# A banded attention feeding two expert layers on one core: programs of the attention stage reordered, routing arithmetic rewritten

### What does this kernel compute?

```python
# attention: q, k, v are (4, 8, 768, 64); 4 sink keys and a causal window of 128 keys
scores = scale * np.matmul(q, k.transpose(0, 1, 3, 2))
scores = np.where(is_sink | in_window, scores, -1e9)
a = np.exp(scores - np.max(scores, axis=-1, keepdims=True))
x = np.matmul(a / (np.sum(a, axis=-1, keepdims=True) + 1e-09), v)   # -> rows (3072, 512)
# layer 1: 8 experts, 512 -> 1024 -> 512, one expert for each row
logits = x @ w_gate
expert_idx = np.argmax(logits, axis=1)
gate_w = softmax(logits)[np.arange(N), expert_idx]
for e in range(E):
    out[expert_idx == e] = gate_w[expert_idx == e, None] * (np.maximum(x[expert_idx == e] @ w1[e], 0) @ w2[e])
# layer 2: the same on the rows of layer 1, logits with a bias for each row's modality
```

### Which lines change?

The programs of PE, ACT, DVE and POOL are reordered. On PE, the weighing of a pair's probabilities stands at odd steps, five behind their scores (it was four, at even steps); turning the rows back, the gate product and the rank counts stand later, in steps of their own, and the order of the two `turned` banks follows. On ACT the exponentials of a step stand ahead of the copy of the pair two steps earlier. The routing on DVE works on negated logits; the running bucket counts are added on PE by two small matmuls (`counts`, `starts`), so that ranks come out as places. The payload copy goes to POOL, `xrow` has three buffers, and the walk ends four steps later, with one more rank product and two copies behind it. The diff, cut to its core (the small helpers `keep_out`, `keep_logits` and `gate_sum` hold ACT instructions that stood in `step`):

```diff
-    rsum = sb("rsum", [P, H], F32)
+    rsum = sb("rsum", [P, 2, H], F32)
...
-    xrow = sb("xrow", [P, 2, ROW], F32)
+    xrow = sb("xrow", [P, 3, ROW], F32)
...
-        for s in range(-PAIRS, 7):
+        for s in range(-PAIRS, 11):
...
-        bank = t_ps[(5 * g + [0, 1, 3, 4][k]) % 2][:, :].rearrange("p (h c n) -> p h c n", h=2, c=2)
+        bank = t_ps[(5 * g + [0, 1, 2, 4][k]) % 2][:, :].rearrange("p (h c n) -> p h c n", h=2, c=2)
...
-            bank = t_ps[(5 * g + [0, 1, 3, 4][k]) % 2]
-            if k == 3:
-                if has(b, 4 * g - 1):
-                    pe.wait_ge(x_ready, b * NBLK + g)
-            elif k == 2:
-                pair_out(4 * g + 1, b)
-            elif has(b, 4 * g - 2 + k):
-                pair_out(4 * g - 2 + k, b)
+            bank = t_ps[(5 * g + [0, 1, 2, 4][k]) % 2]
+            if k == 0:
+                if has(b, 4 * (g - 2)):
+                    pe.wait_ge(x_ready, b * NBLK + (g - 1))
+            elif k >= 2:
+                pair_out(4 * g + 2 * (k - 2), b)
+            elif has(b, 4 * g - 1):
+                pair_out(4 * g - 1, b)
...
         def turn_rows(g, b):
             pe.wait_ge(oT_ready, b * NBLK + (g + 1))
-            bank = t_ps[(5 * (g + 1) + 2) % 2]
-            if has(b, 4 * g + 4):
-                pair_out(4 * g + 4, b)
+            bank = t_ps[(5 * (g + 1) + 3) % 2]
+            if has(b, 4 * g + 5):
+                pair_out(4 * g + 5, b)
...
         def gate(g, b):
             pe.wait_ge(oT_ready, b * NBLK + (g + 1))
+            if has(b, 4 * g + 7):
+                pe.wait_ge(sink_ready, b * NBLK + (g + 2))
...
+            if not has(b, 4 * g + 13):
                 pe.wait_ge(probs_ready, B * STEPS)
-            pe.matmul(ranks_ps[:, 0:E], before, onehot[:, :], start=True, stop=True, skip_group_check=True)
-            pe.matmul(ranks_ps[:, E:2 * E], ones, onehot[:, :], start=True, stop=True, skip_group_check=True)\
+            if has(b, 4 * g - 1):
+                pe.wait_ge(pos_ready, b * NBLK + g)
+            pe.matmul(ranks_ps, before, onehot[:, :], start=True, stop=False, skip_group_check=True)
+            pe.matmul(ranks_ps, ones, counts[:, :], start=False, stop=False, skip_group_check=True)
+            pe.matmul(ranks_ps, ones, starts[:, :], start=False, stop=True, skip_group_check=True)\
               .then_inc(rank_ready, 1)
...
                 scores(s, b)
-            if s % 4 == 1 and has(b, s - 6):
-                rank((s - 6) // 4, b)
-            if s % 2 == 0 and has(b, s - 3):
-                weigh(s - 4, b)
+            if s % 4 == 1 and has(b, s - 10):
+                rank((s - 10) // 4, b)
             if has(b, s - 2):
                 turn(s - 2, b)
-            if s % 4 == 3 and has(b, s - 4):
-                turn_rows((s - 4) // 4, b)
-                gate((s - 4) // 4, b)
+            if s % 2 == 1 and has(b, s - 4):
+                weigh(s - 5, b)
+            if s % 4 == 0 and has(b, s - 5):
+                turn_rows((s - 5) // 4, b)
+            if s % 4 == 2 and has(b, s - 7):
+                gate((s - 7) // 4, b)
 
         walk(pe, step)
+
+        pe.wait_ge(pos_ready, TILES)
+        pe.matmul(ranks_ps, ones, counts[:, :], start=True, stop=False, skip_group_check=True)
+        pe.matmul(ranks_ps, ones, starts[:, :], start=False, stop=True, skip_group_check=True).then_inc(rank_ready, 1)
...
         def step(s, b):
+            if has(b, s):
+                exps(s, b)
             if has(b, s - 2):
                 out_T(s - 2, b)
-            if has(b, s):
-                exps(s, b)
-            if s % 4 == 2 and has(b, s - 3):
-                g = (s - 3) // 4
-                act.wait_ge(out_ready, b * NBLK + (g + 1))
-                if has(b, 4 * g - 1):
-                    act.wait_ge(logits_ready, b * NBLK + g)
-                nc.scalar.copy(oT[:, :, :].rearrange("p k n -> p (k n)"), o_ps[:, :]).then_inc(oT_ready, 1)
-            if s % 4 == 1 and has(b, s + 3):
-                round_q((s + 3) // 4, b)
+            if s % 4 == 3 and has(b, s - 4):
+                keep_out((s - 4) // 4, b)
+            if s % 4 == 0 and has(b, s + 4):
+                round_q((s + 4) // 4, b)
             if s % 2 == 1 and has(b, s + 3):
                 round_k(s + 3, b)
+            if s % 4 == 2 and has(b, s - 7):
+                keep_logits((s - 7) // 4, b)
+            if s % 4 == 1 and has(b, s - 10):
+                gate_sum((s - 10) // 4, b)
...
         def normalise(g, b):
-            if has(b, 4 * (g - 2)):
-
-                dve.wait_ge(scattered[g % 2], b * 16 * (NBLK // 2) + 16 * (g // 2))
-            tile = b * NBLK + g
-            nc.vector.tensor_copy(xrow[:, g % 2, D:ROW],
-                                  pay[:, bass.ds(tile, 1), :].rearrange("p a w -> p (a w)"))
+            if has(b, 4 * (g - 3)):
+
+                dve.wait_ge(scattered[g % 3], b * 16 * (NBLK // 3) + 16 * (g // 3))
             dve.wait_ge(norm_own, b * 2 * NBLK + (2 * g + 2))
             dve.wait_ge(rows_turned, b * NBLK + (g + 1))
-            nc.vector.tensor_tensor(xrow[:, g % 2, 0:D].rearrange("p (h d) -> p h d", h=H),
-                                    t_ps[(5 * (g + 1) + 2) % 2][:, :].rearrange("p (h d) -> p h d", h=H),
-                                    rsum[:, :].unsqueeze(2).broadcast_to([P, H, DH]), ALU.mult).then_inc(x_ready, 1)
+            nc.vector.tensor_tensor(xrow[:, g % 3, 0:D].rearrange("p (h d) -> p h d", h=H),
+                                    t_ps[(5 * (g + 1) + 3) % 2][:, :].rearrange("p (h d) -> p h d", h=H),
+                                    rsum[:, g % 2, :].unsqueeze(2).broadcast_to([P, H, DH]), ALU.mult).then_inc(x_ready, 1)
...
-            choose_expert(nc, dve, (choice_own, b * 3 * NBLK + 3 * g), logits[:, :], gate_small, score, onehot,
-                          cst("descend"), gmax_ready, onehot_ready)
-
-        def keep_ranks(g, b):
+            at = b * 2 * NBLK + 2 * g
+            nc.vector.tensor_reduce(gate_small[:, 1:2], nlogits[:, :], AX.X, ALU.min).then_inc(gmax_ready, 1)
+            dve.wait_ge(gmax_ready, b * NBLK + (g + 1))
+
+            nc.vector.scalar_tensor_tensor(out=score[:, :], in0=nlogits[:, :], scalar=gate_small[:, 1:2],
+                                           in1=cst("descend"), op0=ALU.is_le, op1=ALU.mult).then_inc(choice_own, 1)
+            dve.wait_ge(choice_own, at + 1)
+            nc.vector.tensor_reduce(gate_small[:, 2:3], score[:, :], AX.X, ALU.max).then_inc(choice_own, 1)
+            dve.wait_ge(choice_own, at + 2)
+            nc.vector.tensor_scalar(onehot[:, :], score[:, :], gate_small[:, 2:3], None, ALU.is_equal)\
+              .then_inc(onehot_ready, 1)
+
+        def find_rank(g, b):
             dve.wait_ge(rank_ready, b * NBLK + (g + 1))
-            nc.vector.tensor_copy(ranks[:, :], ranks_ps).then_inc(rank_kept, 1)
+            if isinstance(b, int) and b == 0 and g == 1:
+                nc.vector.tensor_copy(carry[0:1, 0:E], ranks_ps[0:1, :]).then_inc(place_own, 1)
+            nc.vector.tensor_tensor(ranks[:, :], ranks_ps, onehot[:, :], ALU.mult).then_inc(place_known, 1)
 
         def seat(g, b):
-            dve.wait_ge(rank_kept, b * NBLK + (g + 1))
+            dve.wait_ge(place_known, b * 2 * NBLK + (2 * g + 1))
             dve.wait_ge(gsum_ready, b * NBLK + (g + 1))
-            dve.wait_ge(x_ready, b * NBLK + (g + 1))
-            find_place(nc, dve, (place_own, b * 3 * NBLK + 3 * g), ranks[:, 0:E], ranks[:, E:2 * E], carry, onehot, place, place1,
-                       gate_small, None, position[:, g % 2:g % 2 + 1], xrow[:, g % 2, D + 1:D + 2], pos_ready)
+            if has(b, 4 * (g - 3)):
+                dve.wait_ge(scattered[g % 3], b * 16 * (NBLK // 3) + 16 * (g // 3))
+            nc.vector.tensor_reduce(gate_small[:, 5:6], ranks[:, :], AX.X, ALU.add)
+            nc.vector.tensor_scalar(gate_small[:, 4:5], gate_small[:, 3:4], 1e-9, None, ALU.add).then_inc(place_known, 1)
+            nc.vector.tensor_tensor(counts[:, :], counts[:, :], onehot[:, :], ALU.add)
+            dve.wait_ge(place_known, b * 2 * NBLK + (2 * g + 2))
+            nc.vector.reciprocal(xrow[:, g % 3, D + 1:D + 2], gate_small[:, 4:5])
+            nc.vector.tensor_copy(position[:, g % 3:g % 3 + 1], gate_small[:, 5:6]).then_inc(pos_ready, 1)
 
         def step(s, b):
-            if s % 4 == 1 and has(b, s - 6):
-                keep_ranks((s - 6) // 4, b)
+            if s % 4 == 1 and has(b, s - 10):
+                find_rank((s - 10) // 4, b)
             if has(b, s):
                 highest(s, b)
+            if has(b, s - 2):
+                out_T(s - 2, b)
             if s % 4 == 2 and has(b, s + 2):
                 split_q((s + 2) // 4, b)
-            if has(b, s - 2):
-                out_T(s - 2, b)
-            if s % 4 == 3 and has(b, s - 4):
-                normalise((s - 4) // 4, b)
+            if s % 4 == 3 and has(b, s - 8):
+                divide_logits((s - 8) // 4, b)
```

(139 more changed lines are left out.)

### Where does the old version spend its time?

One profiled execution on the slowest core, in us unless ns is written; L12 is line 12 of the kernel. 1 busy time (PEld: TensorE's weight loads), 2 busy tenths in 40 slices (PEclk: granted clock), 3 DMA queues, 4 the chain that ended last, 5 costly groups with the idle time before them and its releaser, 6 DMA issues. The chain is left out here.

```text
span 1070.8 us, 23914 instructions
## 1 busy us (share of the span) xinstructions
PE 982.9 (92%) x6036; PEld 791.2 (74%) x6037; DVE 512.2 (48%) x1535; ACT 474.0 (44%) x1140; POOL 239.8 (22%) x315
## 2 busy tenths in 40 slices
PE   6998989898389999999999999939999999999996
PEld 3776767666368888888888888737888888888884
DVE  4777878788745623536363653645111142111132
ACT  4766667677134533525354543505223253222342
POOL 2223232324331211111131311121112211111221
PEclk7999999999599999999999999969999999999999
DMA  4232323243165411335151551027311133111110
GB/s 160 89 119 92 110 92 106 96 168 123 52 243 193 173 62 40 109 110 197 40 192 40 181 190 40 21 101 286 119 40 40 40 115 130 42 47 40 40 40 2
DMA packets 45124, 110.35 MB, mean 103 GB/s; under 512 B 5933, under 2 KB 6813, under 8 KB 45089
## 3 DMA queue, kind: packets, MB, share of 16 engines
q1 hardware_dynamic: 36064, 86.91, 24.1%
q0 software_dynamic: 8880, 22.43, 5.8%
q10 hardware_dynamic: 144, 0.60, 0.2%
HBM read 86.32 MB, written 25.46 MB: 104 GB/s over the span
## 5 line engine op out<-in xcount | busy, mean ns | idle before, releaser
L935 PE MATMUL h_ps<-slots,xhi 128*128 (+1 forms) x440 | 180.8, 411 | 5.3 <-DVE xlo L1087 4.9
L935 PE MATMUL y_ps<-slots,hThi 128*128 x440 | 180.9, 411 | 3.9 <-DVE hTlo L1143 3.9
L937 PE MATMUL y_ps<-slots,hTlo 128*128 x440 | 174.0, 395 | 0.0
L936 PE MATMUL y_ps<-slots,hThi 128*128 x440 | 173.9, 395 | 0.0
L936 PE MATMUL h_ps<-slots,xhi 128*128 (+1 forms) x440 | 173.6, 395 | 0.0
L937 PE MATMUL h_ps<-slots,xlo 128*128 (+1 forms) x440 | 173.4, 394 | 0.0
L1143 DVE TENSOR_TENSOR hTlo<-hT_ps,hThi 128x512 fp32r<-128x512 f32 x110 | 70.9, 686 | 181.8 <-ACT hThi L1066 181.8
L1087 DVE TENSOR_TENSOR xlo<-x_ps,xhi 128x512 fp32r<-128x512 f32 x57 | 39.4, 691 | 239.5 <-ACT xhi L1041 238.2
L1035 ACT ACTIVATE hid<-h_ps 128x512 f32<-128x512 f32 x110 | 65.8, 598 | 191.6 <-PE h_ps L937 191.6
L1061 ACT ACTIVATE yrow<-y_ps,paybuf 128x512 f32<-128x512 f32 x55 | 37.8, 687 | 216.3 <-PE y_ps L937 216.3
L793 DVE TENSOR_TENSOR slots<-staging,slots 128x1024 f32 x88 | 104.2, 1244 | 6.4 <-ACT slots L787 3.8
(11 more groups left out here) (182 smaller groups left out, 1533.0 us busy)
## 6 DMA issues: line engine op xcount, KB each, us to landing
staging<-in_w SPq DMA_DIRECT2D x48, 1024.0 KB, 6.2
xin<-bucket SPq DMA_DIRECT2D x57, 256.0 KB, 2.7
raw<-in_qk SPq DMA_DIRECT2D x24, 520.0 KB, 3.4
values<-in_v SPq DMA_DIRECT2D x24, 256.0 KB, 3.6
bucket<-zeros POOLq DMA_DIRECT2D x10, 264.0 KB, 2.4
bucket<-zeros SPq DMA_DIRECT2D x6, 264.0 KB, 2.5
paybuf<-bucket POOLq DMA_DIRECT2D x55, 8.0 KB, 2.1
consts<-in_consts ACTq DMA_DIRECT2D x1, 584.0 KB, 5.8
```

What stands on the lines that cost most here:

```text
L935: pe.matmul(out, lhs_hi[:, c, :], hi, start=(start and k == 0), stop=False, skip_group_check=True)
L936: pe.matmul(out, lhs_hi[:, c, :], lo, start=False, stop=False, skip_group_check=True)
L937: mm = pe.matmul(out, lhs_lo[:, c, :], hi, start=False, stop=(stop and k == len(chunks) - 1), skip_group_check=True)
```

### What were the times without the change?

| What | before |
|---|---|
| time, median of 3 | 1074.98 us (1073.21 to 1077.65) |
| profiled execution: time, span | 1072.39 us, 1070.8 us |
| mean granted TensorE clock over the span | 0.973 |
| busy over the span: PE, PEld, DVE, ACT, POOL | 982.9, 791.2, 512.2, 474.0, 239.8 us |
| PE busy in 30 to 240 us of the span, seven stretches of 30 us | 26.53 to 27.59 us each, clock 1.00 |
| PE busy in 320 to 600 us (experts) | 279.22 of 280 us |

### What did the forecast say?

The prediction took PE as the limit of the attention stage, though not full. Its terms summed as -24 + 12 - 5 + 4 = -13 us, giving 1062 us, with a range of 1048 to 1074.

### Faster or slower?

Run time went down by 1.6%.

The changed kernel takes 1058.53 us (median of 4 runs, 1057.83 to 1059.31). The kernel before took 1076.32 us beside it. The ratio is 0.9839, with a 95% interval from 0.9812 to 0.9865: the change makes the kernel faster, by about 17 us.

What follows compares the result with a forecast made beforehand.

Steps and rivals of the forecast that it cites:

- The wait that goes: Attention stage, PE: turning rows back no longer waits for ACT's copy of the block's output; 24 x 1.0 = 24 us gained.
- The wait that comes: Attention stage, PE: a block's fourth turn waits for the bank freed by the third pair's copy; 0.5 us a block, 12 us lost.
- The drain: Behind the last scores: a further block's routing on busy DVE, plus the extra rank product, adds 4 us.
- The small waits: Attention stage: smaller waits, for the one-hot rows and the probabilities, return about 0.2 us a block, 5 us.
- The way to the other side: POOL delays DVE's maxima, bank wait above 1 us a block, longer drain costs 5 us: 1080 us; slower-by-over-0.5% chance 0.12.

### Why was the prediction right?

The forecast was 1062 us (1048 to 1074), faster; the time is 1058.53. The main cause of the gain: in each of 24 blocks PE had stood some 0.8 us for ACT's copy of the block's output before it turned the rows back (10.2 us over 13 blocks of the trace; 1.0 us each at its weight loads); in the new order it makes the next step's scores and turns a pair in that time. With a wait on this copy put back into the changed kernel the time went from 1058.53 to 1080.52 us, 22.0 us, more than the whole gain. The sum, term by term:

| Term of the forecast | forecast | shown |
|---|---|---|
| the wait for the copied output goes | -24 us | -19 us by PE's own row (0.78 us x 24); put back at another place it costs 22.0 us |
| turning a block's fourth pair waits for ACT's copy of the third | +12 us | +10.5 us by PE's row (0.44 us x 24); 13.5 us go with the copy put ahead of the exponentials (1044.99 us) |
| smaller waits of PE go | -5 us | -5 us, by PE's other idle time (2.7 us in 140) |
| a further block's routing behind the last scores | +4 us | -1.7 us, from the last score to the tables in the two traces |
| the experts | 0 | +1.9 us in the profiled pair, cause open |

- **The sum.** By the rows of PE's own waits the attention stage gains 19 + 5 - 10.5 = 13.5 us, and in the two profiled executions its last score product ends 13.3 us earlier. The forecast had 17 us there (-24 + 12 - 5) and a loss of 4 us behind it, where 1.7 us were gained. The two errors lie on opposite sides, so that -13 us forecast stands beside -13.1 us in the profiled pair, and some 17 us by the medians, is in part luck.
- **The wait that goes** was read from PE's rows on ACT's output copy, and the larger of them, 1.0 us a block at the weight loads, was multiplied by the blocks. That is too much: from 100 to 240 us the weight loads' row has 13.3 us, while PE itself was idle for 12.9 us in all, 10.2 of them on this wait. Put back into the changed kernel the wait stood ahead of the scores and cost 0.95 us a block by its row, so the 22.0 us are the price of a wait like the one that went, not of the same one. That PE is what holds the blocks was the premise. It held: with the shorter routing alone, in the old order, DVE was busy 29.53 instead of 31.50 us of 40, PE waited as long as ever (10.2 us in 140), and the kernel took 1072.74 us, 2.0 us less than before.
- **The wait that comes** was worked out from the order on ACT alone: scores, maxima, two exponentials and the copy take 3.2 to 3.3 us from the start of a step, and PE comes for the bank, one of the two in which pairs are turned, after 2.8. The trace has the step begin at 180.56, the copy end at 183.88 (3.32 us), PE there at 183.47 (2.91 us) and released at 183.94, 0.47 us later. One of its terms is short: the maxima begin 1.01 us behind the first score product here, and 1.26 us in the forecast's own rows (182.04 to 183.30), not 0.9. It is still the best step of the forecast, and it also names what the change left lying: with the copy put ahead of the exponentials again on ACT PE is busy 40.00 of 40 us and the kernel takes 1044.99 us.
- **The drain** was the step that failed. One more block's routing was left over behind the last scores, where DVE was busy 9.90 of 10 us: "I add 4 us for it and for the extra rank product". The busy DVE of that stretch was read as a load, to which a block's routing would be added. It is a stall: one DVE instruction, 7.29 us long in both kernels, that ends with POOL's weight splits (272.82 against 272.72 before, 258.18 against 258.16 after). The traces of the three variants run beside them have such an instruction too (7.30 to 7.95 us), and it ends each time within 0.1 us of the last split. The routing that was added costs little beside it. A routing chain without a stall, from reading the logits to the place, takes 2.4 us in the changed kernel (268.13 to 270.57); the stall starts 2.7 us behind the last scores, where it started 4.1 us behind them before, and what follows it until the last place takes 12.4 instead of 13.3 us. So the drain became shorter: 22.4 us from the last score product to the last place, where it took 24.7. The kernel was not run with POOL's splits elsewhere.
- **The small waits** (for the one-hot rows and the probabilities) were put at 5 us. Beside the wait on the copied output PE was idle 2.7 us in 140 before (12.9 less 10.2), which makes 4.7 us over the 246 us of the stage, and 0.1 us after (6.2 less 6.1). How much each of them is worth was not tried.
- **The way to the other side** (POOL delays the maxima, the bank wait grows above 1 us a block) did not come: the wait stayed at 0.44 to 0.56 us a block.

### What carries over to other kernels?

When several engines run fixed programs in step, look for the wait of the engine that holds the pace, and move its consumer behind work that is there anyway; the row of that wait, times its count, is a first price. Take the engine's own row and hold it against all its idle time: here the weight loads' row (13.3 us) was longer than all of PE's idle time in the same stretch (12.9 us). Then follow the new order on every other engine as well: a copy that frees a bank belongs ahead of work whose input has not come, and here two lines on ACT were worth 12 to 14 us, not far from the whole change. A stretch in which an engine is "busy" on few instructions is to be read by the length of one instruction before anything is added to it.

### What did the runs show of the hardware?

A small DVE instruction with two inputs in SBUF can stand still while POOL works through tensor instructions of two inputs. The 128x8 product of the changed kernel that takes 0.26 us in the steady blocks lasted 7.29 us, across three weight splits of POOL and a small POOL copy between them. In the same kernel the 128x8 sum of counts, 0.15 us elsewhere, lasted 2.03 us and ended at 248.90, where two POOL splits ended at 248.88. Maxima that read PSUM kept their 0.70 us beside such splits. With the copy put ahead of the exponentials the long instruction was one with a single tensor input (a 128x8 comparison, 7.95 us, 236.68 to 244.63).

It is no rule that DVE waits for the whole row of splits. In the kernel before, POOL ran two splits one behind the other, and a 128x8 sum that began in the first ended at 260.94, about where the first one ends, while the second ran to 263.24:

```profile
258.56 4.68 POOL L793 TENSOR_TENSOR slots<-staging,slots 128x1024 fp32r<-128x1024 f32 x2 [4.40 <-ACT slots L787]
```

```profile
259.92 1.02 DVE L717 TENSOR_TENSOR place<-ranks,carry 128x8 f32<-128x8 f32 x1 [0.24 <-issue]
```

With the copy put ahead of the exponentials the sum of counts, at 232.87 amid two splits (230.64 to 235.33), took its 0.15 us. In the traces of both kernels and of the three variants the long instruction began while POOL was still issuing a block's scatter ahead of the splits (250.89 in 249.98 to 250.98 in the changed kernel, 265.53 in 264.54 to 265.54 before). Whether that makes the difference was not tried.

The Trainium skill has part of this, in SBUF — State Buffer, section "Who interferes with whom": a DVE instruction with two SBUF inputs contends with a POOL instruction that reads SBUF, and the order of issue decides which of the two is blocked. The traces agree on the blocking. By the records, though, the product of 7.29 us began ahead of the first split (250.89 against 251.01) and was the one that was blocked.
